# Agent attention with two MLPs: the softmax over the keys taken in an early and a late group of blocks, and the weight splits moved into the head of the program

**Trace summary.** How to read it: one execution, slowest core, us unless ns; L and a number is a source line. 1 busy time by engine, 2 the same in 40 slices (tenths; PEclk the granted TensorE clock), 3 DMA queues, 4 the chain that set the end, 5 groups by cost and what they waited for, 6 DMA issues and landing times.

```text
span 1118.8 us, 18754 instructions
## 1 busy us (share of the span) xinstructions
PE 1100.6 (98%) x5188; PEld 918.1 (82%) x5188; DVE 917.9 (82%) x1461; ACT 917.0 (82%) x1744; POOL 839.9 (75%) x1225
## 2 busy tenths in 40 slices
PE   9898999999999999999999999999999999999998
PEld 9876888888888888888888888888888888888886
DVE  4768888888788888888788888888788878888876
ACT  2256888888888888888888888888888888888887
POOL 2346887888788887888788787788788788788770
PEclk9899999999999999999999999999999999999999
DMA  9600000000000000000000000000000000000000
GB/s 375 272 1 1 1 19 19 1 19 19 1 18 19 0 18 19 0 18 19 1 18 19 0 19 19 0 18 19 1 18 19 0 19 19 0 18 9 10 1 19
DMA packets 11837, 30.42 MB, mean 27 GB/s; under 512 B 1568, under 2 KB 8192, under 8 KB 11264
## 3 DMA queue, kind: packets, MB, share of 16 engines
q1 hardware_dynamic: 11776, 29.79, 7.4%
HBM read 23.40 MB, written 6.39 MB: 27 GB/s over the span
## 4 chain that ended last, share of the span: by engine, by line
PE 91%; DVE 3%; ACT 3%; issue 2%; DMA 0%; ACTq 0%; SPq 0%; DVEq 0%
PE ps_y L478 8%; PE ps_h L515 8%; PE ps_h L517 8%; PE ps_h L516 8%; PE ps_o L551 8%; PE ps_o L553 8%; PE ps_y L480 8%; PE ps_o L552 8%; PE ps_h L496 8%; PE ps_y L479 8%; PE ps_h L497 7%; PE ps_y L413 2%; PE ps_h L397 2%; PE ps_job L375 1%; ACT sb_g_hi L614 1%
## 5 line engine op out<-in xcount | busy, mean ns | idle before, releaser
L914 POOL TENSOR_TENSOR sb_g_lo<-sb_square,sb_g_hi 128x500 fp32r<-128x500 f32 x380 | 485.0, 1276 | 31.7
L780 DVE SCALAR_TENSOR_TENSOR ps_h<-sb_square,ps_h 128x500 f32<-128x500 f32 (+1 forms) x400 | 272.0, 680 | 110.1 <-ACT sb_square L606 108.0
L614 ACT ACTIVATE sb_g_hi<-ps_h 128x500 fp32r<-128x500 f32 (+1 forms) x400 | 235.9, 590 | 122.8 <-DVE ps_h L780 110.9
L762 DVE SCALAR_TENSOR_TENSOR sb_g_lo<-ps_h,sb_g_hi 128x500 fp32r<-128x500 f32 (+1 forms) x400 | 270.8, 677 | 37.6 <-ACT sb_g_hi L614 28.1
L767 DVE TENSOR_SCALAR sb_below<-ps_h 128x500 f32<-128x500 f32 (+1 forms) x384 | 259.0, 675 | 10.0 <-PE ps_h L497 9.3
L636 ACT ACTIVATE sb_relu<-ps_h 128x500 f32<-128x500 f32 (+1 forms) x400 | 235.3, 588 | 18.7 <-PE ps_h L517 9.6
L645 ACT ACTIVATE sb_square<-sb_relu 128x500 f32<-128x500 f32 (+1 forms) x400 | 246.8, 617 | 0.6
L606 ACT ACTIVATE sb_square<-sb_below 128x500 f32<-128x500 f32 (+1 forms) x384 | 237.6, 619 | 0.4 <-DVE sb_below L767 0.3
L912 POOL TENSOR_SCALAR sb_g_hi<-sb_square 128x500 fp32r<-128x500 f32 x380 | 229.1, 603 | 0.0
L911 POOL TENSOR_TENSOR sb_gate<-sb_ones 1x1 f32<-1x1 f32 x380 | 70.7, 186 | 156.2 <-ACT sb_square L645 154.8
L478 PE MATMUL ps_y<-sb_g_hi,sb_w_out_hi 128*128 128x500 f32 (+1 forms) x400 | 160.8, 402 | 5.4 <-DVE sb_g_lo L762 3.1
(11 more groups left out here) (95 smaller groups left out, 1279.9 us busy)
## 6 DMA issues: line engine op xcount, KB each, us to landing
sb_q_ring<-in_q SPq DMA_DIRECT2D x25, 250.0 KB, 2.7
sb_kv_ring<-in_k SPq DMA_DIRECT2D x12, 512.0 KB, 8.0
sb_kv_ring<-in_v SPq DMA_DIRECT2D x12, 512.0 KB, 15.0
out<-sb_out_ring SPq DMA_DIRECT2D x24, 250.0 KB, 2.1
sb_w_stage<-in_moe_w_out SPq DMA_DIRECT2D x2, 1024.0 KB, 15.7
sb_w_stage<-in_moe_w_in SPq DMA_DIRECT2D x1, 1024.0 KB, 16.0
sb_w_in<-in_moe_w_in SPq DMA_DIRECT2D x1, 1024.0 KB, 16.2
out<-sb_out_ring SPq DMA_DIRECT2D x1, 240.0 KB, 2.0
```

The costliest lines, as they stand in the source:

```text
L614: nc.scalar.activation(g1_hi[:, place % SPLIT_RING, 0:width(n)], h1_bank(n, place), ACT.Relu).then_inc(g1_hi_ready, 1)
L762: nc.vector.scalar_tensor_tensor(g1_lo[:, slot, 0:columns], h1_bank(n, place), 0.0, as_f32(g1_hi[:, slot, 0:columns]), ALU.max, ALU.subtra ...
L780: nc.vector.scalar_tensor_tensor(h, square1[:, place % WORK_RING, 0:width(n)], 1.0, h, ALU.min, ALU.add).then_inc(g1_summed, 1)
L914: nc.gpsimd.tensor_tensor(g2_lo[:, place % SPLIT_RING, 0:columns], square, as_f32(hi), ALU.subtract).then_inc(g2_split, 1)
```

**Old kernel.**

- Time, median of 3 runs: 1121.38 us (1121.28 to 1121.69)
- Profiled execution, its own time: 1120.79 us
- Its span in the trace: 1118.8 us
- TensorE (PE) matmul busy: 1100.6 us, 98%
- VectorE (DVE) busy: 917.9 us, 82%
- ScalarE (ACT) busy: 917.0 us, 82%
- GpSimd (POOL) busy: 839.9 us, 75%
- Chain of work that ended last: PE 91%, DVE 3%, ACT 3%, issue 2%

**Computes.**

```python
B, N, C, n_agents, D_FF = 1, 12480, 128, 49, 2048
def sm(a, b):
    s = (a @ b.T) / sqrt(C)
    e = exp(s - s.max(-1, keepdims=True))
    return e / (e.sum(-1, keepdims=True) + 1e-9)
agent_v = sm(agents, k) @ v                    # head: softmax of 49 agents over 12480 keys
x = sm(q, agents) @ agent_v                    # 12480 x 128
h = x @ w_in1                                  # MLP 1
g = where(h >= 1, h, where(h <= -1, 0, (h + 1)**2 / 4))
x = g @ w_out1
h = maximum(x @ w_in2, 0)                      # MLP 2
out = (s * h * h + b) @ w_out2
```

**Patch.** Blocks 0 to 5 of the keys are an early group and blocks 6 to 12 a late one. The maximum of the early group is turned and spread while the late blocks are scored, and the early blocks' scores are shifted by it and exponentiated. The late blocks use a maximum over everything (the early group's result takes one slot of the second reduction). Each group has its own PSUM bank for the weighted values and its own sum; the early group is scaled by exp(early maximum - overall maximum) at the end. Block maxima and block sums are stored side by side in SBUF and merged by one reduction for each group, in place of a running maximum and of one TensorE matmul for each block's sum. The filler transposes (`keep_awake`) around the turned maximum are gone. The first weight loads are issued earlier, and all three weights are split by GpSimd before item 0 of MLP 1. ScalarE and GpSimd make the square of the gate for the first 20 items, not 16, and the second matmuls of items 16 to 19 lag by three items.

```diff
--- before.py
+++ after.py
...
@@ -46,6 +47,11 @@
 LAG_FIRST = 4
 FIRST_BANKS = 5
+FIRST_ITEMS = 20
+EARLY = 6
 LOW = 64
...
+        def sharing(n):
+            return isinstance(n, int) and n < FIRST_ITEMS
+        def second_lags(i, j):
+            if first(i):
+                return [LAG_FIRST]
+            n = i * TILES + j if isinstance(i, int) else FIRST_ITEMS + 1
+            if n == TILES:
+                return [LAG_FIRST, LAG1 + 1]
+            if n < FIRST_ITEMS:
+                return [LAG1 + 1]
+            return [LAG1 + 1, LAG1] if n == FIRST_ITEMS else [LAG1]
+        def split_lags(i, j):
+            n = i * TILES + j if isinstance(i, int) else FIRST_ITEMS + 1
+            if n < FIRST_ITEMS:
+                return [2]
+            return [2, 1] if n == FIRST_ITEMS else [1]
+        def y_step(i):
+            return LAG1 if isinstance(i, int) and i == 1 else LAG1 - 1
...
+        top_banks = [h2_ps[1], h2_ps[0]]
+        sum_banks = [h1_ps[1], h1_ps[2]]
+        value_banks = [y_ps, o_ps]
+        def early(n):
+            return n < EARLY
...
                 sp.dma_start(kv_ring[:, n], k[:, n * KV_COLS:(n + 1) * KV_COLS]).then_inc(k_loaded[n], 16)
+                if n == EARLY - 1:
+                    sp.dma_start(w_stage[0][:], w_out1).then_inc(w_out1_loaded, 16)
             sp.dma_start(k_last[:], k[:, FULL_TOKENS:n_tokens]).then_inc(k_loaded[KV_BLOCKS], 16)
...
+            sp.dma_start(w_stage[1][:], w_in2).then_inc(w_in2_loaded, 16)
+            sp.dma_start(s_b_cols[:], s_b).then_inc(scales_loaded, 16)
             for n in range(KV_BLOCKS):
                 sp.wait_ge(a_scored, groups_until(n))
...
-                    sp.dma_start(w_stage[1][:], w_in2).then_inc(w_in2_loaded, 16)
+                    sp.wait_ge(w_out1_split, 1)
+                    sp.dma_start(w_stage[0][:], w_out2).then_inc(w_out2_loaded, 16)
                 if n == 7:
                     sp.dma_start(w_in1_sb[:], w_in1).then_inc(w_in1_loaded, 16)
             sp.dma_start(v_last_sb[:], v_last).then_inc(v_loaded[KV_BLOCKS], 16)
-            sp.dma_start(s_b_cols[:], s_b).then_inc(scales_loaded, 16)
-            sp.wait_ge(w_out1_split, 1)
-            sp.dma_start(w_stage[0][:], w_out2).then_inc(w_out2_loaded, 16)
...
-            def sum_exp(n):
-                rows = block_rows(n)
-                pe.wait_ge(a_block_sum, n + 1)
-                pe.matmul(o_ps[:, 0:TWICE * n_agents], ones[0:rows, :], twice(a_block[0:rows, n % 2], rows), start=(n == 0),
-                          stop=(n == KV_BLOCKS), skip_group_check=True).then_inc(a_sum_spread, 1)
+            def turn_max(n):
+                pe.wait_ge(a_max_merged, n + 1)
+                pe.transpose(job_ps[0:n_agents, 0:128], a_maxes[:, EARLY] if n == 0 else a_max[:], ident[:]).then_inc(a_max_turned, 1)
+            def spread_max(n):
+                pe.wait_ge(a_top_ready, n + 1)
+                if n == 1:
+                    pe.wait_ge(a_scores_kept, GROUPS)
+                pe.matmul(top_banks[n][:, 0:n_agents], a_tops[:, n:n + 1].to_broadcast([n_agents, 128]), ident[0:n_agents, 0:n_agents],
+                          start=True, stop=True).then_inc(a_max_spread, 1)
+            def spread_sum(n):
+                pe.wait_ge(a_sum_ready, n + 1)
+                pe.matmul(sum_banks[n][:, 0:n_agents], ones[:], a_sum[:, n], start=True, stop=True).then_inc(a_sum_spread, 1)
...
-                    mm = pe.matmul(y_ps[:, 0:TWICE * n_agents], values, twice(a_scores[0:rows, n * KV_TILES + t], rows),
-                                   start=(n == 0 and t == 0), stop=(n == KV_BLOCKS and t == LAST_TILES - 1), skip_group_check=True)
+                    mm = pe.matmul(value_banks[not early(n)][:, 0:TWICE * n_agents], values, twice(a_scores[0:rows, n * KV_TILES + t], rows),
+                                   start=(n in (0, EARLY) and t == 0), stop=(n in (EARLY - 1, KV_BLOCKS) and t == block_tiles(n) - 1),
+                                   skip_group_check=True)
...
             pe.wait_ge(agents_loaded, 16)
             for g in range(GROUPS):
                 score_k(g)
+                if g + 1 == groups_until(EARLY + 1):
+                    turn_max(0)
+                if g + 1 == groups_until(EARLY + 2):
+                    spread_max(0)
             score_q(0, 0, 0)
-            pe.wait_ge(a_max_merged, BLOCKS)
-            pe.transpose(o_ps[0:n_agents, 0:128], a_max1[:], ident[:]).then_inc(a_max_turned, 1)
-            keep_awake(6)
-            pe.wait_ge(a_max_ready, 1)
-            pe.matmul(h2_ps[1][:, 0:n_agents], a_max[:].to_broadcast([n_agents, 128]), ident[0:n_agents, 0:n_agents],
-                      start=True, stop=True).then_inc(a_max_spread, 1)
-            keep_awake(6)
             for n in range(BLOCKS):
-                sum_exp(n)
+                if n == 1:
+                    pe.wait_ge(t_shifted, 1)
+                    turn_max(1)
+                if n == 2:
+                    spread_max(1)
+                if n == KV_BLOCKS - 2:
+                    pe.wait_ge(consts_ready, 9)
+                    turn_probs(0)
+                    spread_sum(0)
                 if n == KV_BLOCKS:
-                    pe.wait_ge(consts_ready, 7)
-                    turn_probs(0)
+                    spread_sum(1)
                 weigh_v(n)
...
-                    if first(i):
-                        multiply_g1(i, phase, j, LAG_FIRST)
-                    if isinstance(i, int) and i == 1 and j == 0:
-                        for lag in range(LAG_FIRST, LAG1, -1):
-                            multiply_g1(i, phase, j, lag)
-                    if not first(i):
-                        multiply_g1(i, phase, j, LAG1)
+                    for lag in second_lags(i, j):
+                        multiply_g1(i, phase, j, lag)
...
-            for g in range(GROUPS):
-                keep_scores(g)
-            act.wait_ge(consts_ready, 7)
+            act.wait_ge(consts_ready, 9)
+            for n in range(BLOCKS):
+                for g in range(groups_until(n - 1) if n else 0, groups_until(n)):
+                    keep_scores(g)
+                if n >= EARLY + 3:
+                    exp_block(n - EARLY - 3)
+            for n in range(BLOCKS - EARLY - 3, EARLY):
+                exp_block(n)
             exp_q(0)
-            for n in range(BLOCKS):
+            act.wait_ge(a_drop_ready, 1)
+            nc.scalar.activation(a_factor[:], a_drop[:], ACT.Exp, scale=SCALE).then_inc(a_factor_ready, 1)
+            for n in range(EARLY, BLOCKS):
                 exp_block(n)
...
                 for j in range(TILES):
-                    if first(i):
-                        at_least(act, square1_ready, j - WORK_RING + 1)
-                        act.wait_ge(h1_ready, j + 1)
-                        nc.scalar.activation(below[:, j % WORK_RING], h1_bank(j, j), ACT.Relu,
+                    n, place, there = item(i, phase, j, 0)
+                    if there and sharing(n):
+                        at_least(act, square1_ready, n - WORK_RING + 1)
...
-                    if first(i) or isinstance(i, int) and i == 1 and j == 0:
-                        round_g1(i, phase, j, 2)
-                    if not first(i):
-                        round_g1(i, phase, j, 1)
+                    if first(i) and KEPT + j < len(m_parts):
+                        round_m(KEPT + j)
+                    for lag in split_lags(i, j):
+                        round_g1(i, phase, j, lag)
...
+            def max_block(n):
+                rows, slot = block_rows(n), n + (not early(n))
                 dve.wait_ge(a_scores_kept, groups_until(n))
-                if n == 0:
-                    nc.vector.tensor_reduce(a_max1[:], by_agent(n), AX.X, ALU.max).then_inc(a_max_merged, 1)
-                else:
-                    at_least(dve, a_max_merged, n - 1)
-                    nc.vector.tensor_reduce(a_block[0:rows, n % 2], by_agent(n), AX.X, ALU.max).then_inc(a_block_max, 1)
-                    dve.wait_ge(a_block_max, n)
-                    dve.wait_ge(a_max_merged, n)
-                    nc.vector.tensor_tensor(a_max1[0:rows], a_max1[0:rows], a_block[0:rows, n % 2], ALU.max).then_inc(a_max_merged, 1)
-            max_q(0)
-            dve.wait_ge(a_max_turned, 1)
-            nc.vector.tensor_reduce(a_max[:], o_ps[0:n_agents, 0:128], AX.X, ALU.max).then_inc(a_max_ready, 1)
-            shift_q(0)
+                nc.vector.tensor_reduce(a_maxes[0:rows, slot], by_agent(n), AX.X, ALU.max).then_inc(a_block_max, 1)
+            def merge_max(n):
+                slots = slice(0, EARLY) if n == 0 else slice(EARLY, BLOCKS + 1)
+                dve.wait_ge(a_block_max, EARLY if n == 0 else BLOCKS)
+                at_least(dve, a_max_merged, n)
+                nc.vector.tensor_reduce(a_maxes[:, EARLY] if n == 0 else a_max[:], a_maxes[:, slots].rearrange("p t a -> p a t"),
+                                        AX.X, ALU.max).then_inc(a_max_merged, 1)
```

(157 more changed lines are left out.)

5 lines of the change are left out of this document (2 added, 3 removed).

**Estimate beforehand.** The prediction took the head's wait for the maximum over all keys, and TensorE idle beside a nearly full VectorE in the second chunk, as limits: 9.5 + 2.3 = 11.8 us, 1121.4 - 11.8 = 1109.6 us, range 1106.5 to 1112.8 us.

**Effect.** The edit hardly moved the run time (-0.43%).

| | before | after |
|---|---|---|
| Time, median of 5 runs | 1121.28 us (1120.69 to 1121.69) | 1116.86 us (1113.93 to 1118.42) |
| Profiled execution, its own time | 1120.79 us | 1118.42 us |
| Its span in the trace | 1118.8 us | 1116.2 us |

The ratio is 0.9957 with a 95% interval of 0.9937 to 0.9976: faster, by 4.4 us, where 11.8 us were forecast. The times now spread over 4.5 us; these five of the kernel before spread over 1 us, but 14 later ones of it over 4.3 us (1118.55 to 1122.84 us). The profiled execution was the slowest of the five after the change.

What follows compares the result with a forecast made beforehand.

Steps and rivals of the forecast that it cites:

- The head: Before MLP 1: values follow the query scores directly, so M starts at 54.6 us and not 64.14 us, 9.5 us earlier.
- the last chain on VectorE: End of the head, before M: a longer last step on VectorE may cost 0.3 us.
- the overall maximum: In the head, needed after the first block of values: may cost 0.4 us of waiting.
- the second chunk: Start of MLP 1's second chunk: moving the split and four items' work returns 2.3 of 3.5 us lost on TensorE.
- The loop: After the start of MLP 1's second chunk: taken as untouched, with no term in the sum.
- the way to a slower kernel: Slowed scoring, gaps with a falling granted clock and a stalled second chunk lose both gains: 1124 us; chance of slower 0.02.
- the price of waiting for the maximum: Head before the change: first multiplication with values at 36.8 us, held back by the maximum over all keys.

**Why the prediction was wrong.**

The change made the kernel faster, as forecast, but by 4.4 us (1121.28 to 1116.86 us), where 11.8 us were forecast; the time lies outside the range of 1106.5 to 1112.8 us. The gain is the head's: M, the matrix made from the agent values, starts 6.9 us earlier in the profiled execution. Most of what was expected on top went wrong with the four more items shared by ScalarE and GpSimd. With 16 shared items and their lags as before the change, and all else kept, the kernel took 1110.5 us, inside the range.

- **The head came, but smaller.** The forecast was that the values can be weighed right behind the scores, so that M starts at 54.6 us and not at 64.1 us, 9.5 us earlier. It started at 57.25 us. The forecast was worked out from an execution in which TensorE scored at half pace until about 10 us, and the profiled execution after the change had a similar start (21 matmuls from 5.5 to 9.5 us in both), so the two can be compared: the term was 2.6 us too large. TensorE waited 1.43 us for the last chain on VectorE (denominator, reciprocal, weight, part, rest, agent values), where the sum allowed 0.3 us more than before and left out that TensorE had already waited 0.52 us before; and 0.81 us for the overall maximum, not 0.4 us. These are 1.1 and 0.4 us of the 2.6 us; 0.3 us more is the first multiplication with values, at 31.2 us where 30.9 us were allowed, and the rest lies in many short pieces. In five kernels with the same head that scored at full pace from the start, M started at 54.4 to 54.9 us; that this meets the forecast is luck, as the full pace (2.3 us) makes up for waits that it had too short. With the head changed alone the kernel took 1113.0 us, 8.1 us below the kernel before.
- **The step that failed is the second chunk.** The forecast was that moving four items' work from VectorE to ScalarE and GpSimd, and the weight split into the head, brings 2.3 of 3.5 us idle on TensorE back. The stretch from item 16 to item 24 got 1.2 us longer instead, 21.8 us where it had taken 20.6 us. The limit was read from busy shares, VectorE at 9.4 of 10 us. But items 16 to 19 have three PSUM banks, not the five of the first chunk, and the shared way goes through ScalarE, GpSimd, VectorE, ScalarE and VectorE before a bank is free; TensorE waited for that last operation while VectorE was busy for 4.67 of 7 us. With 16 shared items and the split still in the head the stretch took 19.2 us; with 16 items and the split back in the second chunk 20.6 us. So the split alone brought 1.4 us there, and the four items cost 2.6 us: 1.2 us by the longer chain and 1.4 us by half clock. The chain's part stays at full clock (20.4 us with 20 items against 19.2 us). The four items came with lags one longer for their second matmuls, and no run separates the two; nor did any run give these items more banks.
- **The loop was not untouched.** The forecast took it as unchanged, since its code is. ScalarE's pause at the end of each turn was about 2.1 us and not 1.65 us, and the program fetched 51 instruction packets and not 46. The loop took 872.4 us where it had taken 870.8 us, and 870.0 us with 16 shared items, which have four instructions fewer on ScalarE. Adding four tiny copies to the kernel with 16 items did the same: six packets more, and 872.0 us in place of 870.0 us for the same 336 items. The loop had been put at nothing in the sum; it cost 1.7 us.
- **The clock was left out of the sum.** The forecast named a fall of the granted clock in new gaps only as the way to a slower kernel, and put it at nothing. In the profiled execution the granted clock was 0.62 over the 4.5 us in which M is made (1.6 us lost: M to item 16 took 28.5 us, and 26.9 us at full clock) and 0.51 for 7 us of the second chunk (1.4 us lost). Filler on TensorE before M brought the kernel to 1114.7 us. What lets the clock fall in one execution and not in another of the same kernel stays open.
- **The spread.** The changed kernel took 1113.9 to 1118.4 us. Two things differ between its executions. After a start at half pace the values are first multiplied 2.3 us later (31.24 us, and 28.9 us or earlier after a full start), now that scoring is on the path. And the mean granted clock was 0.995 in the three slowest (1116.9 to 1118.4 us) and 0.996 and 0.997 in the other two (1114.6 and 1113.9 us). The kernel before varies too, from 1118.6 to 1122.8 us over 14 executions.
- **What the forecast did not see.** Part of the idle head before the change had a cause of its own: a merge on VectorE that took 3.66 us and not 0.21 us, next to GpSimd's subtraction. Holding that subtraction back took the long merge away and gave the kernel before 3.7 us (1117.4 us): the first multiplication with values came 1.7 us earlier, and its block ran at full clock and took 1.7 us less. In the changed kernel the maxima have no operation with two SBUF inputs left, and no merge stalls. How much of its gain is owed to that wasn't measured. The forecast took the time until 36.8 us as the price of waiting for the maximum; the sum took its end in, the reason wasn't given.

The sum between the two profiled executions closes: 6.9 us from the head, less 1.6 us while M is made, 1.2 us in the second chunk and 1.7 us in the loop, with 0.2 us gained at the end, is 2.6 us, the difference of the spans. Against the forecast the second chunk is 3.5 us short, the head 2.6 us, and the clock at M and the loop, which had no term, 1.6 and 1.7 us. The medians differ by 4.4 us and not 2.6 us because the profiled execution was the slowest of five; how these 1.8 us divide over start and clock isn't settled.

**What to carry to other kernels.**

Where work moves from a full engine to idle ones, follow one item through the new chain and count the buffers it holds: with three banks the chain's length was the limit although no engine was full. When a stage is freed from a wait, see what that wait had hidden (here the pace of TensorE's first microseconds, 2.3 us) and look for an instruction that takes many times its usual length, such as the 3.66 us merge, before building around it. Read a loop's pauses and the instruction packets after any change ahead of it: four instructions cost 2 us in code that nobody touched. And compare the granted clocks of two kernels before putting a difference of 1 to 3 us down to an edit: here half clock can make up 3.0 of 6.4 us.

**What was not expected of the hardware.**

- A VectorE operation with two SBUF inputs (128x49, 0.21 us) took 3.66 us beside a GpSimd subtraction of 4.53 us, while reductions and operations with one input in PSUM kept their times beside such a subtraction in the changed kernel (0.85 and 0.55 us, elsewhere 0.83 and 0.55 us).
- Four instructions ahead of ScalarE's loop changed how much is fetched per turn: 45 and 51 instruction packets of queue 14, of about 8 KB each (0.42 MB by 51), with pauses of 1.65 and about 2.05 us on ScalarE. The Trainium skill, "Advanced Engine Details and Errata", section "ISA Cache", gives lines of 16 KB; packets of that size were seen on the other instruction queue (0.23 MB by 14).
- The profile's granted clock can read 1.00 in the first 10 us while matmuls pass at the pace of half clock, 5.3 per us in place of 9.3.
- Half clock came after short waits. In the kernel after, TensorE's longest idle time between 36 us and the fall of the granted clock at 59 us was 1.43 us; with the same wait the clock stayed full in the kernel with four copies more on ScalarE.
